# Attention and two MLPs on one core: one weight rounding and the first gated group of the second MLP change places in their queues

## The chip, the cores and the metric

The kernel runs on one core of a Trainium2 chip. The metric is the device time of one execution in microseconds (us), lower is better. Three runs of the kernel before gave 610.55, 614.32 and 615.76 us; their median is 614.32 us.

## What is computed

Block attention, then two MLPs on its output, all in float32:

```python
x = attn(q, k, v)                                   # 2 x 8 heads, 768 tokens, 64 -> 1536 x 512
h = x @ w_in1;  g = max(h, 0) + alpha * min(h, 0);  x = g @ w_out1     # 512 -> 2048 -> 512
h = x @ w_in2
P = a0 + a1*h + a2*h**2 + a3*h**3
Q = 1 + |b0|*|h| + |b1|*h**2
out = (P / (Q + 1e-6)) @ w_out2
```

## The kernel before

Five engines run their own in-order queues: PE (TensorE, matmuls), DVE (VectorE), ACT (ScalarE), POOL (GpSimd) and SP (SyncE, which issues the DMAs). Each waits on semaphores that the others raise; a wait holds back everything behind it on the same engine.

**Splitting.** Every operand of the MLPs is held as an upper half (rounded to fp32r, written by ACT, names ending in `_hi`) and a lower half (what the rounding left, `_lo`). A product is three matmuls: hi·hi (L973), hi·lo (L974, L975). ACT writes the upper halves with one copy helper, so all of them carry L558. Lower halves of `w_out` come from POOL (L527), those of `w_in` from POOL (L522) and later DVE (L832), those of `g` from DVE (L819 first MLP, L857 second).

**First MLP.** The 1536 tokens are four chunks of 384, the hidden width 16 groups of 128: 64 steps, step i being chunk i//16, group f = i%16. In step i PE computes `hidden1(i)` (12 matmuls into PSUM bank `hid[i%2]`) and, two steps late, `output1(i-2)` (12 matmuls into four `acc` banks), with attention stages of the next chunk between them. DVE makes `g` in place in the `hid` bank (L842, L844), ACT copies it out as `g_hi` (`g1_high(i)`), DVE subtracts it for `g_lo` (`g1_low(i)`), which is the first thing in its next step. `hidden1(i)` for i of 2 and more waits for `dve_g >= i-1`, that is for `g1_low(i-2)`, because it reuses that bank.

**Start of the MLP.** Before the loop, each engine goes through a hand-written list of attention stages (`FIRST_PE`, `FIRST_ACT`, `FIRST_DVE`); WI and WO in `FIRST_ACT` are the first upper halves of `w_in` and `w_out`. Weights come in pairs of groups: the DMA for `w_out` groups 0 and 1 raises `w_out_loaded[0]`, that for 2 and 3 `w_out_loaded[1]`, that for 4 and 5 `w_out_loaded[2]`. In step i of the first chunk ACT also rounds `w_in` and `w_out` of group i+3 (`weights(0, f + 3)`). The first attention pair of the next chunk (pair 4) has its scores on PE behind `hidden1(2)` (L935), softmax on DVE (L787, then L795 to L799) and ACT (exponentials L584), transposes on PE behind `hidden1(3)` (L942), and its value product behind `output1(1)` (L963, which needs the DMAs into `vw`). In step 2 ACT does the exponentials of pair 4 behind `weights(0, 4)` of step 1.

**Second MLP.** 64 steps again. PE: `hidden2(i)` into one of four banks (`hid2` is att0, att1, hid0, hid1), `output2(i-4)` behind it; in the first two steps the last two `output1` stand there instead. `hidden2(i)` for i of 4 and more waits for `dve_g2 >= i-3`, that is `g2_low(i-4)`. The chain for one group e is: ACT `habs` and `poly` (L701, L702); DVE two steps on `poly` (L866, L868); POOL `qpart` (L548, L550); ACT Ln and Exp (L711, L714), which overwrite the bank with the reciprocal; DVE three operations that refine it and multiply (L879, L882, L885); ACT `high(e)`, the upper half of g; DVE `g2_low(e)` (L857). In step i the engines do the first half of group i, then in the order of the code `high(i-2)`, Ln and Exp of group i-1, the three DVE operations of group i-1. In step 1 the last chunk of the first MLP's result is also taken over: ACT copies four `acc` banks to `x_hi` (`chunk_done`), DVE makes `x_lo` (`chunk_low`, L826); `output2(0)` waits for it because it reuses the `acc` banks.

Of the kernel before, what the change touches and what calls it, by code (L numbers as in the profile page):

```python
# [13 lines left out]
def attention_two_mlps(nc, q, k, v, w_in1, w_out1, alpha, w_in2, w_out2, a_coef, b_coef, out):  # L14
# [39 lines left out]
    STEPS = NCH * FT  # L54
    R1, R2 = 2, 5
    LAG1, LAG2 = 2, 4
# [10 lines left out]
    KQ, KX, SC, NM, TR, PV, AV, SU, HD, WI, WO = range(11)  # L67
# [10 lines left out]

    FIRST_ACT = [(0, KQ), (1, KQ), (0, SC), (2, KQ), (1, SC), (0, SU), (0, TR), (3, KQ), (1, SU), (1, TR), (2, SC),
                 (2, SU), (0, PV), (2, TR), (3, SC), (0, WI), (3, SU), (3, TR), (1, PV), (2, PV), (1, WI), (3, PV),  # L80
                 (2, WI), (0, WO), (1, WO), (2, WO)]

    FIRST_DVE = [(0, KQ), (0, KX), (1, KQ), (1, KX), (0, SC), (1, SC), (0, NM), (2, KQ), (1, NM), (2, KX), (3, KQ),
                 (2, SC), (3, KX), (2, NM), (3, SC), (0, PV), (3, NM), (1, PV), (2, PV), (3, PV)]
# [76 lines left out]
    with ExitStack() as ctx:  # L161
# [394 lines left out]
        def _(act):  # L556
            def copy(dst, src):
                return act.activation(dst, src, ACT.Identity)  # L558
# [44 lines left out]
            def slot(c, f, n):  # L603

                for j, stage in stages(c, f, n):
                    attention(j, stage)
# [11 lines left out]
            def weights(m, f):  # L618
                w_in_high(m, f)
                w_out_high(m, f)  # L620

            def chunk_done(c, dims):

                for d in dims:
                    if d < KD - 1:
                        act.wait_ge(pe_x2, (KD - 1) * c + d + 1)
                    else:
                        act.wait_ge(pe_o, FT * (c + 1))
                    if c < 2:
                        if c == 0 and d == 0:  # L630
                            act.wait_ge(pool_vs, VG)
                        copy(y_raw[:, c, d, :], acc[d][:, 0:CH]).then_inc(act_y, 1)
                    else:
                        act.wait_ge(pe_h, FT * (c + 1))
                        copy(x_hi[:, c % 2, d, :], acc[d][:, 0:CH]).then_inc(act_x2, 1)

            def store_tile(n, t):

                i = n * TT + t
                if t < TT - 1:  # L640
                    act.wait_ge(pe_y, (TT - 1) * n + t + 1)
                else:
                    act.wait_ge(pe_o2, FT * (n + 1))
                if n:
                    act.wait_ge(out_stored[t], 16 * n)
                copy(out_sb[:, t, :], acc[i % KD][:, :]).then_inc(act_out, 1)
# [11 lines left out]
            def g1_high(i):  # L658
                act.wait_ge(dve_h, i + 1)
                copy(g1_hi[:, i % R1, :], hid[i % 2][:, 0:CH]).then_inc(act_g, 1)  # L660

            for i in range(STEPS):
                c, f = i // FT, i % FT
                if i == FT + FT // 2:
                    act.wait_ge(consts_loaded, 32)
                    act.activation(ab[:, 4:6], ab[:, 4:6], ACT.Abs).then_inc(act_ab, 1)
                    act.wait_ge(act_ab, 1)
                slot(c + 1, f, 0)
                if i < R1:
                    g1_high(i)  # L670
                if i >= FT and f == LAG1 - 1:
                    chunk_done(c - 1, (0, 1))
                slot(c + 1, f, 1)
                if i >= FT and f == LAG1 - 1:
                    chunk_done(c - 1, (2, 3))
                slot(c + 1, f, 2)
                if c == 0:

                    if f + 3 < FT:
                        weights(0, f + 3)  # L680
                if i >= LAST + LW:
                    weights(1, i - LAST - LW)
                if i >= R1:
                    act.wait_ge(pe_o, i - R1 + 1)
                    g1_high(i)

            def high(e):

                act.wait_ge(dve_gf, e + 1)
                if e >= R2:  # L690
                    act.wait_ge(pe_o2, e - R2 + 1)
                copy(g2_hi[:, e % R2, :], hid2[e % 4][:, 0:CH]).then_inc(act_g2, 1)

            for i in range(STEPS + 2):
                n, f = i // FT, i % FT
                if i < STEPS:
                    act.wait_ge(pe_h2, i + 1)
                    if i >= R3:
                        act.wait_ge(dve_gf, i - R3 + 1)
                    hb = hid2[i % 4][:, 0:CH]  # L700
                    act.activation(habs[:, i % 2, :], hb, ACT.Abs)  # L701
                    act.activation(poly[:, i % R3, :], hb, ACT.Identity, scale=ab[:, 3:4], bias=ab[:, 2:3]).then_inc(act_b, 1)  # L702
                if 2 <= i < STEPS:
                    high(i - 2)
                if i == LAG1 - 1:
                    chunk_done(NCH - 1, range(KD))
                if 1 <= i <= STEPS:

                    e = i - 1
                    act.wait_ge(pool_q, e + 1)  # L710
                    act.activation(logq[:, e % 2, :], qpart[:, e % 2, :], ACT.Ln, bias=one_eps[:, 0:1]).then_inc(act_ln, 1)  # L711
                    act.wait_ge(act_ln, e + 1)
                    act.wait_ge(dve_c2, e + 1)
                    act.activation(hid2[e % 4][:, 0:CH], logq[:, e % 2, :], ACT.Exp, scale=-1.0).then_inc(act_recip, 1)  # L714
                if i >= STEPS:
                    high(i - 2)
                if 3 <= i < 3 + LW:
                    weights(1, FT - LW + i - 3)
                if n in (1, 2) and 5 <= f < 5 + KD:

                    act.wait_ge(pe_h2, FT * n)
                    copy(x_hi[:, n - 1, f - 5, :], y_raw[:, n - 1, f - 5, :]).then_inc(act_x3, 1)
                if 1 <= n < NCH and f in (LAG2 - 1, LAG2):
                    for t in (0, 1) if f < LAG2 else (2,):
                        store_tile(n - 1, t)
# [5 lines left out]
        def _(dve):  # L731
# [103 lines left out]
            for i in range(STEPS):  # L835
                c, f = i // FT, i % FT
# [18 lines left out]
            def g2_low(e):  # L855
                dve.wait_ge(act_g2, e + 1)
                dve.tensor_tensor(g2_lo[:, e % R2, :], hid2[e % 4][:, 0:CH], g2_hi[:, e % R2, :].bitcast(F32),  # L857
                                  ALU.subtract).then_inc(dve_g2, 1)

            for i in range(STEPS + 2):  # L860
                n, f = i // FT, i % FT
                if i < STEPS:

                    dve.wait_ge(act_b, i + 1)
                    hb = hid2[i % 4][:, 0:CH]
                    dve.tensor_tensor(poly[:, i % R3, :], hb, poly[:, i % R3, :], ALU.mult).then_inc(dve_c1, 1)  # L866
                    dve.wait_ge(dve_c1, i + 1)
                    dve.scalar_tensor_tensor(out=poly[:, i % R3, :], in0=poly[:, i % R3, :], scalar=ab[:, 1:2], in1=hb,  # L868
                                             op0=ALU.add, op1=ALU.mult).then_inc(dve_c2, 1)
                if i >= 2:  # L870
                    g2_low(i - 2)
                if i == LAG1 - 1:
                    chunk_low(NCH - 1)
                if 1 <= i <= STEPS:

                    e = i - 1
                    dve.wait_ge(act_recip, e + 1)
                    nw, rc = newton[:, e % 2, :], hid2[e % 4][:, 0:CH]
                    dve.scalar_tensor_tensor(out=nw, in0=qpart[:, e % 2, :], scalar=one_eps[:, 0:1], in1=rc,  # L879
                                             op0=ALU.add, op1=ALU.mult).then_inc(dve_t, 1)  # L880
                    dve.wait_ge(dve_t, e + 1)
                    dve.scalar_tensor_tensor(out=rc, in0=nw, scalar=2.0, in1=rc, op0=ALU.subtract, op1=ALU.mult,  # L882
                                             reverse0=True).then_inc(dve_u, 1)
                    dve.wait_ge(dve_u, e + 1)
                    dve.scalar_tensor_tensor(out=rc, in0=poly[:, e % R3, :], scalar=ab[:, 0:1], in1=rc,  # L885
                                             op0=ALU.add, op1=ALU.mult).then_inc(dve_gf, 1)
                if 3 <= i < 3 + LW:
                    split_w_in(FT - LW + i - 3)
                if n in (1, 2) and 5 <= f < 5 + KD:
                    dve.wait_ge(act_x3, KD * (n - 1) + f - 4)  # L890
                    dve.tensor_tensor(x_lo[:, n - 1, f - 5, :], y_raw[:, n - 1, f - 5, :], x_hi[:, n - 1, f - 5, :].bitcast(F32),
                                      ALU.subtract).then_inc(dve_x3, 1)
# [223 lines left out]
```

## Time and profile before

| | |
|---|---|
| median of three runs | 614.32 us (610.55 to 615.76) |
| profiled execution, its own time | 614.57 us |
| its span, first to last instruction | 612.8 us |
| PE busy in the span | 601.3 us (98%) |
| DVE, ACT, POOL busy | 428.4, 298.7, 197.0 us |
| mean granted TensorE clock | 0.994 |

The profile is of one execution; times in it count from the start of its span. The execution took 1.77 us more than its span, for what lies before the first and after the last instruction. A line of a timeline gives start, duration, engine, line, operation and the names it writes and reads; the square bracket at its end is the idle time of that engine just before it and what ended it. A clock of 1.00 is 2.4 GHz, 0.50 is 1.2 GHz.

### The profile page before, as it was taken

What the parts mean: (1) busy time and instruction counts of PE and PEld (TensorE: products, weight loads), DVE (VectorE), ACT (ScalarE), POOL (GpSimd) and SP (SyncE); (2) the same over time, 40 slices, a digit from 0 to 9 for tenths busy, and PEclk for the clock granted to TensorE, in tenths of its full rate; (3) what the DMA queues carried; (4) which work ended last, traced back from release to release, by engine and by line L of the source; (5) the groups of instructions that cost most, each with busy time, mean ns of one, the idle gap of its engine ahead of it and who ended that gap; (6) DMA issues with size and microseconds to landing.
All of it is one profiled execution on the core that took longest, in us unless ns stands there. A gap on an engine that the chain in (4) does not pass through costs nothing.

```text
span 612.8 us, 10693 instructions
## 1 busy us (share of the span) xinstructions
PE 601.3 (98%) x3959; PEld 560.8 (92%) x3959; DVE 428.4 (70%) x977; ACT 298.7 (49%) x742; POOL 197.0 (32%) x221
## 2 busy tenths in 40 slices
PE   8879999999999999999999999999999999999997
PEld 7679999999999999999999898998999989989996
DVE  3856566665775656645555699878977888877875
ACT  3955543233222332223333686557665675566564
POOL 4564639200000000001223474343343443443441
PEclk9979999999999999999999999999999999999999
DMA  8999925323321122003433200001000100001001
GB/s 200 208 252 214 211 38 95 63 47 66 64 47 29 30 52 49 3 5 100 138 112 107 91 1 1 2 1 51 2 2 0 49 5 1 1 0 52 1 1 51
DMA packets 96563, 37.43 MB, mean 61 GB/s; under 512 B 70960, under 2 KB 89920, under 8 KB 96320
## 3 DMA queue, kind: packets, MB, share of 16 engines
q1 hardware_dynamic: 96512, 36.75, 25.8%
q8 instruction: 31, 0.51, 0.4%
q14 instruction: 20, 0.16, 0.1%
HBM read 32.71 MB, written 3.15 MB: 58 GB/s over the span
## 4 chain that ended last, share of the span: by engine, by line
PE 92%; SPq 5%; DVE 1%; DMA 1%; issue 1%; ACT 0%
PE acc L973 15%; PE acc L975 15%; PE acc L974 14%; PE hid L973 11%; PE hid L975 11%; PE hid L974 11%; PE att L973 4%; PE att L975 4%; PE att L974 4%; PE att L963 2%; PE att L935 2%; SPq L339 2%; PE att L942 1%; SPq L277 1%; SPq L299 1%; DMA w_out_raw<-in_moe_w_out_dram 1%
## 5 line engine op out<-in xcount | busy, mean ns | idle before, releaser
L973 PE MATMUL hid<-x_hi,w_in_hi 128*128 128x384 f32 x384 | 130.6, 340 | 3.1 <-DVE g_lo L819 3.1
L975 PE MATMUL hid<-x_hi,w_in_lo 128*128 128x384 f32 x384 | 130.3, 339 | 0.0
L974 PE MATMUL hid<-x_lo,w_in_hi 128*128 128x384 f32 x384 | 129.7, 338 | 0.0
L527 POOL TENSOR_TENSOR w_out_lo<-w_out_raw,w_out_hi 128x512 fp32r<-128x512 f32 x32 | 41.3, 1295 | 211.1 <-ACT w_out_hi L558 210.9
L558 ACT ACTIVATE g_hi<-hid 128x384 fp32r<-128x384 f32 x96 | 48.4, 504 | 91.8 <-PE acc L975 84.6
L548 POOL TENSOR_SCALAR qpart<-habs,ab 128x384 f32<-128x384 f32 x64 | 43.9, 686 | 143.0 <-ACT poly L702 142.3
L973 PE MATMUL acc<-g_hi,w_out_hi 128*128 128x384 f32 x256 | 89.5, 350 | 0.0
L974 PE MATMUL acc<-g_lo,w_out_hi 128*128 128x384 f32 x256 | 86.3, 337 | 0.0
L975 PE MATMUL acc<-g_hi,w_out_lo 128*128 128x384 f32 x256 | 86.2, 337 | 0.0
L973 PEld LDWEIGHTS hid<-x_hi,w_in_hi 128*128 128x128 f32 x384 | 72.7, 189 | 4.8 <-issue 3.4
L975 PE MATMUL acc<-w_out_hi,g_lo 128*128 128x512 f32 x192 | 76.1, 396 | 0.0
L974 PE MATMUL acc<-w_out_lo,g_hi 128*128 128x512 f32 x192 | 75.6, 394 | 0.0
L973 PE MATMUL acc<-w_out_hi,g_hi 128*128 128x512 f32 x192 | 75.5, 393 | 0.0
L974 PEld LDWEIGHTS hid<-x_lo,w_in_hi 128*128 128x128 f32 x384 | 72.7, 189 | 1.3
L975 PEld LDWEIGHTS hid<-x_hi,w_in_lo 128*128 128x128 f32 x384 | 72.6, 189 | 0.0
L842 DVE TENSOR_SCALAR g_neg<-hid,prelu_alpha 128x384 f32<-128x384 f32 x64 | 39.4, 615 | 46.2 <-PE hid L975 46.2
L819 DVE TENSOR_TENSOR g_lo<-hid,g_hi 128x384 fp32r<-128x384 f32 x64 | 35.5, 555 | 51.4 <-ACT g_hi L558 50.6
L550 POOL TENSOR_TENSOR qpart<-qpart,habs 128x384 f32<-128x384 f32 x64 | 65.8, 1029 | 5.3
L973 PEld LDWEIGHTS acc<-g_hi,w_out_hi 128*128 128x128 f32 x256 | 48.2, 188 | 2.8 <-issue 2.0
L974 PEld LDWEIGHTS acc<-g_lo,w_out_hi 128*128 128x128 f32 x256 | 48.2, 188 | 0.0
L975 PEld LDWEIGHTS acc<-g_hi,w_out_lo 128*128 128x128 f32 x256 | 48.1, 188 | 0.0
L584 ACT ACTIVATE att<-att,nmax 128x120 f32<-128x120 f32 x78 | 24.6, 367 | 46.9 <-DVE nmax L787 46.9
(162 smaller groups left out, 1133.3 us busy)
## 6 DMA issues: line engine op xcount, KB each, us to landing
w_in_raw<-in_moe_w_in_dram SPq DMA_DIRECT2D x32, 256.0 KB, 4.2
w_out_raw<-in_moe_w_out_dram SPq DMA_DIRECT2D x16, 512.0 KB, 4.4
vw<-in_v_dram SPq DMA_DIRECT2D x32, 120.0 KB, 5.8
out_dram<-out_sb SPq DMA_DIRECT2D x12, 256.0 KB, 2.0
q_raw<-in_q_dram SPq DMA_DIRECT2D x48, 48.0 KB, 2.2
k_raw<-in_k_dram SPq DMA_DIRECT2D x44, 52.0 KB, 2.2
vs_raw<-in_v_dram SPq DMA_DIRECT2D x2, 768.0 KB, 7.3
k_raw<-in_k_dram SPq DMA_DIRECT2D x20, 48.0 KB, 2.1
```

Of the source, the lines that this page charges most:

```text
L339: sp.dma_start(vw0[0:KW, 1:UNITS, h, :], windows_of(0, h, 0)).then_inc(v0_loaded[p], 16)
L527: pool.tensor_tensor(w_out_lo[:, f, :], w_out_raw[:, f, :], w_out_hi[f][:, :].bitcast(F32), ALU.subtract).then_inc(pool_w_out, 1)
L548: pool.tensor_scalar(qpart[:, i % 2, :], habs[:, i % 2, :], ab[:, 5:6], ab[:, 4:5], ALU.mult, ALU.add).then_inc(pool_qb, 1)
L550: pool.tensor_tensor(qpart[:, i % 2, :], qpart[:, i % 2, :], habs[:, i % 2, :], ALU.mult).then_inc(pool_q, 1)
L558: return act.activation(dst, src, ACT.Identity)
L584: last = act.activation(scores_of(bk, h, n), scores_of(bk, h, n), ACT.Exp, scale=-1.0, bias=nmax[:, s, i:i + 1], accum_out=sums_of(bk, h)[ ...
L819: dve.tensor_tensor(g1_lo[:, i % R1, :], hid[i % 2][:, 0:CH], g1_hi[:, i % R1, :].bitcast(F32), ALU.subtract).then_inc(dve_g, 1)
L842: dve.tensor_scalar(g_neg[:, :], hb, 0.0, prelu_alpha[:, f:f + 1], ALU.min, ALU.mult).then_inc(dve_m, 1)
L935: last = pe.matmul(scores_of(bk, h, u // 2)[tokens, :], qt[rows, s, u * QT:(u + 1) * QT], kt[rows, s, u, :], start=True, stop=True)
L973: pe.matmul(dst, lhs[0], rhs[0], start=start, stop=False)
L974: pe.matmul(dst, lhs[0], rhs[1], start=False, stop=False)
L975: return pe.matmul(dst, lhs[1], rhs[0], start=False, stop=stop)
```

## The change

It touches ACT's and DVE's order at two places; PE, POOL and SP keep theirs.

First, the third WO leaves `FIRST_ACT`, and the same instruction is issued in step 0 of the first MLP, behind `g1_high(0)`. Second, in the second MLP group 0 is finished early: Ln, Exp and the three DVE operations of group 0 move from step 1 to step 0, `high(0)` and `g2_low(0)` from step 2 to step 1, ahead of `chunk_done` and `chunk_low`. From step 2 on the order is the old one, except that `high(0)` and `g2_low(0)` are no longer in step 2.

```diff
--- before.py
+++ after.py
@@ -78,7 +78,7 @@
 
     FIRST_ACT = [(0, KQ), (1, KQ), (0, SC), (2, KQ), (1, SC), (0, SU), (0, TR), (3, KQ), (1, SU), (1, TR), (2, SC),
                  (2, SU), (0, PV), (2, TR), (3, SC), (0, WI), (3, SU), (3, TR), (1, PV), (2, PV), (1, WI), (3, PV),
-                 (2, WI), (0, WO), (1, WO), (2, WO)]
+                 (2, WI), (0, WO), (1, WO)]
 
     FIRST_DVE = [(0, KQ), (0, KX), (1, KQ), (1, KX), (0, SC), (1, SC), (0, NM), (2, KQ), (1, NM), (2, KX), (3, KQ),
                  (2, SC), (3, KX), (2, NM), (3, SC), (0, PV), (3, NM), (1, PV), (2, PV), (3, PV)]
@@ -676,6 +676,8 @@
                 slot(c + 1, f, 2)
                 if c == 0:
 
+                    if f == 0:
+                        w_out_high(0, 2)
                     if f + 3 < FT:
                         weights(0, f + 3)
                 if i >= LAST + LW:
@@ -700,13 +702,14 @@
                     hb = hid2[i % 4][:, 0:CH]
                     act.activation(habs[:, i % 2, :], hb, ACT.Abs)
                     act.activation(poly[:, i % R3, :], hb, ACT.Identity, scale=ab[:, 3:4], bias=ab[:, 2:3]).then_inc(act_b, 1)
-                if 2 <= i < STEPS:
+                if 3 <= i < STEPS:
                     high(i - 2)
-                if i == LAG1 - 1:
+                if i == 1:
+                    high(0)
                     chunk_done(NCH - 1, range(KD))
-                if 1 <= i <= STEPS:
-
-                    e = i - 1
+                if i != 1 and i <= STEPS:
+
+                    e = max(i - 1, 0)
                     act.wait_ge(pool_q, e + 1)
                     act.activation(logq[:, e % 2, :], qpart[:, e % 2, :], ACT.Ln, bias=one_eps[:, 0:1]).then_inc(act_ln, 1)
                     act.wait_ge(act_ln, e + 1)
@@ -867,13 +870,14 @@
                     dve.wait_ge(dve_c1, i + 1)
                     dve.scalar_tensor_tensor(out=poly[:, i % R3, :], in0=poly[:, i % R3, :], scalar=ab[:, 1:2], in1=hb,
                                              op0=ALU.add, op1=ALU.mult).then_inc(dve_c2, 1)
-                if i >= 2:
+                if i >= 3:
                     g2_low(i - 2)
-                if i == LAG1 - 1:
+                if i == 1:
+                    g2_low(0)
                     chunk_low(NCH - 1)
-                if 1 <= i <= STEPS:
-
-                    e = i - 1
+                if i != 1 and i <= STEPS:
+
+                    e = max(i - 1, 0)
                     dve.wait_ge(act_recip, e + 1)
                     nw, rc = newton[:, e % 2, :], hid2[e % 4][:, 0:CH]
                     dve.scalar_tensor_tensor(out=nw, in0=qpart[:, e % 2, :], scalar=one_eps[:, 0:1], in1=rc,
```

ACT at the end of `FIRST_ACT` and in step 0 of the first MLP, before (`g1_hi` from `hid0` is `g1_high(0)`, the number directly behind `w_out_hi` and `w_in_hi` is the group, the one behind the underscore a buffer):

```order
L558 ACTIVATE w_out_hi0_72<-w_out_raw_88 128x512 [waits w_out_loaded0]
L558 ACTIVATE w_out_hi1_73<-w_out_raw_88 128x512 [waits w_out_loaded0]
L558 ACTIVATE w_out_hi2_74<-w_out_raw_88 128x512 [waits w_out_loaded1]
L558 ACTIVATE g1_hi_116<-hid0 128x384 [waits dve_h]
L558 ACTIVATE w_in_hi3_54<-w_in_raw_67 128x512 [waits pool_v0,w_in_loaded1]
L558 ACTIVATE w_out_hi3_75<-w_out_raw_88 128x512 [waits w_out_loaded1]
L558 ACTIVATE g1_hi_116<-hid1 128x384 [waits dve_h]
```

and after:

```order
L558 ACTIVATE w_out_hi0_72<-w_out_raw_88 128x512 [waits w_out_loaded0]
L558 ACTIVATE w_out_hi1_73<-w_out_raw_88 128x512 [waits w_out_loaded0]
L558 ACTIVATE g1_hi_116<-hid0 128x384 [waits dve_h]
L558 ACTIVATE w_out_hi2_74<-w_out_raw_88 128x512 [waits w_out_loaded1]
L558 ACTIVATE w_in_hi3_54<-w_in_raw_67 128x512 [waits pool_v0,w_in_loaded1]
L558 ACTIVATE w_out_hi3_75<-w_out_raw_88 128x512 [waits w_out_loaded1]
L558 ACTIVATE g1_hi_116<-hid1 128x384 [waits dve_h]
```

`g1_high(0)` now stands ahead of the copy that waits for `w_out_loaded[1]`.

ACT at the start of the second MLP, before (`att0`, `att1`, `hid0` are the banks of groups 0, 1, 2):

```order
L701 ACTIVATE habs_119<-att0 128x384 [waits pe_h2]
L702 ACTIVATE poly_118<-att0,ab_98 128x384
L701 ACTIVATE habs_119<-att1 128x384 [waits pe_h2]
L702 ACTIVATE poly_118<-att1,ab_98 128x384
L558 ACTIVATE x_hi_90<-acc0 128x384 [waits pe_h,pe_x2]
L558 ACTIVATE x_hi_90<-acc1 128x384 [waits pe_h,pe_x2]
L558 ACTIVATE x_hi_90<-acc2 128x384 [waits pe_h,pe_x2]
L558 ACTIVATE x_hi_90<-acc3 128x384 [waits pe_h,pe_o]
L711 ACTIVATE logq_121<-qpart_120,one_eps_99 128x384 [waits pool_q]
L714 ACTIVATE att0<-logq_121 128x384 [waits dve_c2,act_ln]
L701 ACTIVATE habs_119<-hid0 128x384 [waits pe_h2]
L702 ACTIVATE poly_118<-hid0,ab_98 128x384
```

and after:

```order
L703 ACTIVATE habs_119<-att0 128x384 [waits pe_h2]
L704 ACTIVATE poly_118<-att0,ab_98 128x384
L714 ACTIVATE logq_121<-qpart_120,one_eps_99 128x384 [waits pool_q]
L717 ACTIVATE att0<-logq_121 128x384 [waits dve_c2,act_ln]
L703 ACTIVATE habs_119<-att1 128x384 [waits pe_h2]
L704 ACTIVATE poly_118<-att1,ab_98 128x384
L558 ACTIVATE g2_hi_123<-att0 128x384 [waits dve_gf]
L558 ACTIVATE x_hi_90<-acc0 128x384 [waits pe_h,pe_x2]
L558 ACTIVATE x_hi_90<-acc1 128x384 [waits pe_h,pe_x2]
L558 ACTIVATE x_hi_90<-acc2 128x384 [waits pe_h,pe_x2]
L558 ACTIVATE x_hi_90<-acc3 128x384 [waits pe_h,pe_o]
L703 ACTIVATE habs_119<-hid0 128x384 [waits pe_h2]
```

Ln and Exp of group 0 moved ahead of `habs` of group 1, and `g2_hi` of group 0 ahead of the four copies to `x_hi`.

DVE at the same place, before:

```order
L866 TENSOR_TENSOR poly_118<-att0,poly_118 128x384 [waits act_b]
L868 SCALAR_TENSOR_TENSOR poly_118<-poly_118,ab_98,att0 128x384 [waits dve_c1]
L866 TENSOR_TENSOR poly_118<-att1,poly_118 128x384 [waits act_b]
L868 SCALAR_TENSOR_TENSOR poly_118<-poly_118,ab_98,att1 128x384 [waits dve_c1]
L826 TENSOR_TENSOR x_lo_91<-acc0,x_hi_90 128x384 [waits act_x2]
L826 TENSOR_TENSOR x_lo_91<-acc1,x_hi_90 128x384 [waits act_x2]
L826 TENSOR_TENSOR x_lo_91<-acc2,x_hi_90 128x384 [waits act_x2]
L826 TENSOR_TENSOR x_lo_91<-acc3,x_hi_90 128x384 [waits act_x2]
L879 SCALAR_TENSOR_TENSOR newton_122<-qpart_120,one_eps_99,att0 128x384 [waits act_recip]
L882 SCALAR_TENSOR_TENSOR att0<-newton_122,att0 128x384 [waits dve_t]
L885 SCALAR_TENSOR_TENSOR att0<-poly_118,ab_98,att0 128x384 [waits dve_u]
L866 TENSOR_TENSOR poly_118<-hid0,poly_118 128x384 [waits act_b]
```

and after:

```order
L869 TENSOR_TENSOR poly_118<-att0,poly_118 128x384 [waits act_b]
L871 SCALAR_TENSOR_TENSOR poly_118<-poly_118,ab_98,att0 128x384 [waits dve_c1]
L883 SCALAR_TENSOR_TENSOR newton_122<-qpart_120,one_eps_99,att0 128x384 [waits act_recip]
L886 SCALAR_TENSOR_TENSOR att0<-newton_122,att0 128x384 [waits dve_t]
L889 SCALAR_TENSOR_TENSOR att0<-poly_118,ab_98,att0 128x384 [waits dve_u]
L869 TENSOR_TENSOR poly_118<-att1,poly_118 128x384 [waits act_b]
L871 SCALAR_TENSOR_TENSOR poly_118<-poly_118,ab_98,att1 128x384 [waits dve_c1]
L860 TENSOR_TENSOR g2_lo_124<-att0,g2_hi_123 128x384 [waits act_g2]
L829 TENSOR_TENSOR x_lo_91<-acc0,x_hi_90 128x384 [waits act_x2]
L829 TENSOR_TENSOR x_lo_91<-acc1,x_hi_90 128x384 [waits act_x2]
L829 TENSOR_TENSOR x_lo_91<-acc2,x_hi_90 128x384 [waits act_x2]
L829 TENSOR_TENSOR x_lo_91<-acc3,x_hi_90 128x384 [waits act_x2]
```

The three operations of group 0 now stand ahead of group 1's `poly`, and `g2_lo` of group 0 (in the before of this list it stands two rows further down) ahead of the four `x_lo`.

## Rows read from the trace of the kernel before

**Rows 1.** Page: busy us, share of span, instructions.
```profile
PE 601.3 (98%) x3959; PEld 560.8 (92%) x3959; DVE 428.4 (70%) x977; ACT 298.7 (49%) x742; POOL 197.0 (32%) x221
```

**Rows 2.** Stretches: us, busy of each engine, PEclk, DMA share, GB/s.
```profile
38.00:39.00 1.00, 0.00 (x0) 0.00 (x0) 0.00 (x0) 0.88 (x2) 0.00 (x0) 0.91 1.05 286
39.00:39.80 0.80, 0.00 (x0) 0.00 (x0) 0.64 (x2) 0.80 (x3) 0.08 (x1) 0.50 0.91 279
45.60:46.00 0.40, 0.40 (x3) 0.40 (x4) 0.40 (x5) 0.00 (x0) 0.00 (x0) 0.94 0.59 51
```

**Rows 3.** Timeline of ACT and DVE around the first stall.
```profile
35.45 0.57 DVE L844 SCALAR_TENSOR_TENSOR hid<-hid,g_neg 128x384 f32<-128x384 f32 x1
...
38.12 0.63 ACT L558 ACTIVATE w_out_hi<-w_out_raw 128x512 fp32r<-128x512 f32 x1 [2.25 <-DMA w_out_raw<-in_moe_w_out_dram]
...
38.66 0.47 ACT L558 ACTIVATE g_hi<-hid 128x384 fp32r<-128x384 f32 x1
...
39.16 0.56 DVE L819 TENSOR_TENSOR g_lo<-hid,g_hi 128x384 fp32r<-128x384 f32 x1 [1.58 <-ACT g_hi L558]
```

**Rows 4.** Timeline of PE behind that stall.
```profile
39.87 0.66 PE L973 MATMUL hid<-x_hi,w_in_hi 128*128 128x384 f32 x1 [3.09 <-DVE g_lo L819]
...
47.69 0.34 PE L973 MATMUL hid<-x_hi,w_in_hi 128*128 128x384 f32 x1
...
49.80 0.82 PE L942 MATMUL att<-ident,probs 128*120 128x128 f32 x6
...
52.66 0.92 PE L963 MATMUL att<-pt,vw 120*64 120x64 f32 x24
```

**Rows 5.** Chain that ended last: the scores of the next pair.
```profile
61.11 0.78 PE att L935 x24
```

**Rows 6.** Timeline of ACT and DVE: what the softmax of pair 4 waits for.
```profile
43.08 0.63 ACT L558 ACTIVATE w_out_hi<-w_out_raw 128x512 fp32r<-128x512 f32 x1 [1.20 <-DMA w_out_raw<-in_moe_w_out_dram]
...
46.39 0.34 ACT L584 ACTIVATE att<-att,nmax 128x120 f32<-128x120 f32 x1 [2.67 <-DVE nmax L787]
...
48.78 0.53 DVE L799 TENSOR_TENSOR probs<-att,prec 128x360 f32<-128x360 f32 x1
```

**Rows 7.** Stretches at the later PE stall and behind PE's last matmul.
```profile
348.00:349.00 1.00, 0.00 (x0) 0.00 (x0) 1.00 (x2) 0.97 (x3) 0.64 (x1) 1.00 0.00 0
...
610.00:613.00 3.00, 0.00 (x0) 0.00 (x0) 0.00 (x0) 0.35 (x1) 0.00 (x0) 0.88 0.62 241
```

**Rows 8.** Timeline, start of the second MLP.
```profile
339.24 1.02 POOL L550 TENSOR_TENSOR qpart<-qpart,habs 128x384 f32<-128x384 f32 x1
...
342.48 1.64 ACT L558 ACTIVATE x_hi<-acc 128x384 fp32r<-128x384 f32 x4
...
342.62 0.56 DVE L866 TENSOR_TENSOR poly<-att,poly 128x384 f32<-128x384 f32 x1 [2.99 <-ACT poly L702]
...
343.74 1.95 DVE L826 TENSOR_TENSOR x_lo<-acc,x_hi 128x384 fp32r<-128x384 f32 x4
...
344.01 0.61 ACT L711 ACTIVATE logq<-qpart,one_eps 128x384 f32<-128x384 f32 x1
...
345.60 0.60 DVE L879 SCALAR_TENSOR_TENSOR newton<-qpart,one_eps,att 128x384 f32<-128x384 f32 x1
...
348.49 0.55 DVE L857 TENSOR_TENSOR g_lo<-att,g_hi 128x384 fp32r<-128x384 f32 x1
...
349.19 0.41 PE L973 MATMUL att<-x_hi,w_in_hi 128*128 128x384 f32 x1 [1.41 <-DVE g_lo L857]
```

**Rows 9.** Timeline: third g_lo of the second MLP and hidden2(6).
```profile
356.50 0.55 DVE L857 TENSOR_TENSOR g_lo<-hid,g_hi 128x384 fp32r<-128x384 f32 x1
...
357.63 0.34 PE L973 MATMUL hid<-x_hi,w_in_hi 128*128 128x384 f32 x1
```

**Rows 10.** Timeline of SP: the last DMAs for pair 4's value product.
```profile
43.71 2.01 SPq L359 DMA_DIRECT2D vw<-vsum  x2
```

**Rows 11.** Stretch behind that issue, columns as in rows 2.
```profile
46.00:47.00 1.00, 1.00 (x8) 1.00 (x7) 1.00 (x10) 0.61 (x5) 0.00 (x0) 1.00 0.32 62
```

## Prediction

> **What bounds the kernel now.** I read the page first: PE is busy 98% of the span [rows 1], so whatever the other engines do costs time only where PE stands still or runs at a lower clock. The list of waits, read next for PE alone, has two long ones: 3.09 us before `hidden1(2)`, ended by DVE's `g_lo` [rows 4], and 1.41 us before `hidden2(4)`, ended by DVE's `g_lo` of the second MLP [rows 8]. Both are places that the diff touches. The third view is the table of stretches with the granted clock: while PE stands in the first stall its clock falls from 1.00 to 0.50, and it is back only in the stretch from 45.6 to 46.0 [rows 2]. So the first stall costs twice, once as idle time and once as work at half clock.
>
> **The first edit.** Why does PE stand at 36.78 (39.87 less 3.09)? The reader follows it back through the timeline of ACT and DVE [rows 3]. The `g` of step 0 is ready in PSUM at 36.02 (35.45 + 0.57). ACT is free from 35.87 (38.12 less its idle 2.25), but its next instruction is the third upper half of `w_out`, whose DMA lands only at 38.1; `g_hi` stands behind it and starts at 38.66. DVE, idle from 37.58 (39.16 less 1.58), then makes `g_lo` by 39.72, and PE follows 0.15 later.
>
> *Idle time.* With `g_hi` ahead of that copy it runs from about 36.05 to 36.52 (0.47 long). DVE is the next limit: it is busy with the next pair's transposes until 37.58, then `g_lo` takes 0.56, to 38.14, and PE starts 0.15 later, at 38.29. The stall shrinks from 3.09 to 1.51: 1.58 us won. A stall remains, since DVE's work did not move.
>
> *Clock.* In rows 2 the mean of 0.91 between 38 and 39 says that the clock was full for 0.82 of that microsecond (0.82 + 0.18 x 0.5 = 0.91), so it fell at 38.8, 2.0 us after PE stopped. At the other stall, 1.41 us long, it stayed at 1.00, and behind PE's last matmul 0.88 over 3 us means that at least 2.2 us without any matmul went by at full clock [rows 7]. A stall of 1.51 is like the former, and PE works again at 38.29, before the point at which the clock fell. So I take it that the clock stays up. From 39.87 to 47.69 PE does 12 matmuls of `hidden1(2)`, 24 scores and 12 matmuls of `output1(0)` [rows 4]: 7.82 us. At full clock 12 matmuls take 2.11 (47.69 to 49.80, `hidden1(3)`), the scores 0.78 [rows 5], with 0.1 for the change between them: 5.10. The difference is 2.72 us. Bounds: 0, if the clock falls all the same and for as long, and 2.9, if nothing stands between scores and matmuls and the groups run a little tighter.
>
> *What is late next.* `hidden1(3)` would then end at 38.29 + 5.10 + 2.11 = 45.50, and behind it stand pair 4's transposes, which wait for the softmax. On ACT the exponentials stand behind the fifth upper half of `w_out`, whose DMA lands at 43.08 [rows 6]; SP's order is untouched, so this doesn't come earlier. Before, the exponentials started at 46.39 and waited for DVE; now the scores end at 38.29 + 2.11 + 0.88 = 41.3, DVE is done with its first half before 43, and ACT starts at 43.08 + 0.54 (the pace of the two copies in rows 3), at 43.62: 2.77 earlier. The second half of the probabilities, done at 49.31 before, is done at 46.54, and its transposes start at 46.69; without that wait they would start at 45.50 + 0.41 (half of 0.82). So 0.8 us is given back. Bounds: 0, if that DMA lands 0.8 us sooner, and 2, if it lands 1.2 later.
>
> *Costed at nothing.* The moved copy itself starts at 38.12 either way, since it waits for its DMA; without that cover it would be 0.5 us later, and `w_in` group 3 behind it with it, which PE needs only at 43.4. Behind it on ACT everything moves 0.4 us earlier, as `g_hi` no longer stands between. Pair 4's value product would start at 49.2 instead of 52.66 [rows 4] and needs its values: SP issues the last of them until 45.72 [rows 10], and between 46 and 47 the DMA engines are only 0.32 busy [rows 11], so little is outstanding by then. I take no wait there; the bound is 3.5 us, since the trace shows only that they were there at 52.66.
>
> First edit: 1.58 + 2.72 - 0.8 = 3.5 us.
>
> **The second edit.** Group 0's chain is now not cut by group 1. `qpart` of group 0 is done at 340.26 [rows 8]; Ln (0.61) and an Exp, taken as equally long, end at about 341.5, when DVE is idle: its idle 2.99 before 342.62 is the gap into which the three operations go. Five DVE operations from 345.60 to 348.49 took 2.89, so 0.58 each: three of them end at 343.3. ACT's `high(0)` then takes 0.5, to 343.8, while DVE does `poly` of group 1 (two, to 344.4), and `g_lo` of group 0 ends at about 345.0 instead of 349.04. PE needs it at 347.8 (349.19 less 1.41), so the stall goes with 2.8 us to spare.
>
> What pays: the four `x_hi` copies wait behind `high(0)`, and end at 343.8 + 1.64 = 345.4, 1.3 later than before; the four `x_lo` (1.95) end at 345.0 + 1.95 = 346.95. Only `output2(0)` waits for these, at 347.8 + 2.1 = 349.9: hidden by 2.9 us. Ln of group 0 makes ACT wait for POOL until 340.26; behind it stand `habs` and `poly` of group 1, which were done at 342.6 before and, at 0.5 to 0.6 each, start about when Exp ends, so nothing is held back.
>
> What is late next is DVE. It is packed from 345.6 on, and wins only the idle time that is filled: after `x_lo` it does `poly` of group 2 (two, to 348.1) and starts the three operations of group 1, 0.95 us earlier than before (349.04), while PE is 1.41 earlier. The tightest place I find is `hidden2(6)`: `g_lo` of group 2 ends at 357.05 before and would end at 356.1; PE would want it 0.15 ahead of 357.63 - 1.41 = 356.22, so at 356.07 [rows 9]. That is even: 0.0 to 0.1 lost. Bounds of this edit: 1.5 (all of it) down to 0.4 (DVE's order runs into POOL's more often and loses a microsecond in these steps). I take 1.4.
>
> **The sum.** 3.5 + 1.4 = 4.9 us off the profiled execution's own 614.57: 609.7. The median of the three runs, 614.32, lies 0.25 lower; on its scale 609.4 us, 0.8% faster.
>
> The Trainium skill (TensorE: Matmul & The Clock Gate, section "What's actually happening") says that the monitor behind the clock runs freely and isn't reset at a kernel's start. By that rule the same stall can cost the clock in one execution and not in another, here too with 1.5 us; the rows show two falls, both behind more than the remaining idle time, and one stall that kept its clock, so the trace neither shows nor excludes it.
>
> **Rivals.** (a) The clock falls all the same at 38.8. It came back some 5.8 us after PE resumed (39.87 to about 45.65), so it would be at half from 38.8 to 44.1: 5.3 us at half speed lose 2.65, but the 0.8 of the softmax is then covered. 609.4 + 1.85 = 611.3. For it: the stall remains, half as long. Against: rows 7. (b) No wait for the softmax, because the fifth `w_out` lands earlier: 608.6. For it: landings in this crowded stretch vary; against: SP's order is the same. (c) The second stall moves instead of going: DVE, or a later landing of that `w_out`, takes back most of 1.4: 610.8. For it: DVE is packed; against: the even margin above. (d) Slower than before: pair 4's values land just before 52.66. PE then stands from 49.2 to 52.66, 3.5 us, longer than the stall that was removed, the clock falls there as it did in rows 2, and what follows costs the 2.7 us of half clock again; with 1.4 won later, 614.3 + 1.3 = 615.6. It decides from a landing behind 49.2 on, and needs a stall beyond 2 us to cost the clock. For it: nothing shows the landing itself; against: rows 10 and 11.
>
> **Chances and range.** Forecast (609.4, within 0.7) 58%; (a) 10%; (b) 14%; (c) 13%; (d) 5%. The range from 607.8 to 612.0 holds all but (d) and the ends of the others. A measurement of this kernel tells about 1% from no change, here 608.2 and below, or 620.5 and above. Below 608.2 are a good third of (b), a fifth of the forecast's share (the three runs before spread over 5 us) and little else: 0.18 with both; I say 0.2. Slower by over 1% would need (d) twice: 0.02. Within 1%: 0.78.
>
> **What would show it.** Right: `hidden1(2)` starts near 38.3 with PEclk at 1.00 from 36 to 46; PE's transposes behind `hidden1(3)` wait some 0.8 us for DVE's probabilities; the value product starts near 49.2; the score matmuls of the next pair start near 57.6 instead of 61.1 and every later step keeps that lead; no PE idle before `hidden2(4)`. Wrong: PEclk 0.50 between 39 and 44; PE idle before the value product; a new PE idle before one of `hidden2(5)` to `hidden2(8)`, ended by DVE's `g_lo`; a stall in the first chunk ended by a weight's lower half from POOL.

## The result, and the profile after

The changed kernel takes 609.85 us (median of 13 runs, 608.13 to 611.52). The kernel before, run beside it, takes 613.0 (13 runs, 610.47 to 615.76). The ratio is 0.9946, 95% interval 0.993 to 0.9962: 3.3 us faster, with 2.3 to 4.3 left open. Forecast was 609.4, so the time came out 0.45 us from it; the change was forecast as 4.9 us and is 3.3. The two profiled executions differ by more, 614.57 less 609.2, 5.4 us.

The busy row of the page, after, beside [rows 1]:

```profile
PE 599.0 (99%) x3959; PEld 559.2 (92%) x3959; DVE 427.9 (70%) x977; ACT 299.0 (49%) x742; POOL 197.0 (32%) x221
```

PE is busy 2.3 us less with the same 3959 matmuls. Their number didn't change, so they took less time each; the stretches below put that down to the clock.

The timeline of PE after (start us, us, engine, line, operation, out<-in, count, idle before and what ended it), beside [rows 4, 5]:

```profile
37.12 0.34 PE L979 MATMUL hid<-x_hi,w_in_lo 128*128 128x384 f32 x1
38.56 0.41 PE L977 MATMUL hid<-x_hi,w_in_hi 128*128 128x384 f32 x1 [1.11 <-DVE g_lo L822]
...
45.90 0.82 PE L946 MATMUL att<-ident,probs 128*120 128x128 f32 x6
...
57.13 0.85 PE L939 MATMUL att<-kt,qt 64*64 64x120 f32 x24
```

The first stall is 1.11 us where it was 3.09. The transposes of pair 4 follow without idle time, and the scores of pair 5 start at 57.13 (in the timeline of before at 61.04, some hundredths ahead of the chain's figure in [rows 5]). Counted from the moment at which PE stops (37.45 here, 38.56 less 1.11; 36.78 before), the stretch to those scores is 19.7 us instead of 24.3: 4.6 us, of which 2.0 is the shorter stall. ACT after, beside [rows 3, 6]:

```profile
36.73 0.49 ACT L558 ACTIVATE g_hi<-hid 128x384 fp32r<-128x384 f32 x1 [1.11 <-DVE hid L847]
38.57 0.63 ACT L558 ACTIVATE w_out_hi<-w_out_raw 128x512 fp32r<-128x512 f32 x1 [1.34 <-DMA w_out_raw<-in_moe_w_out_dram]
...
42.25 0.63 ACT L558 ACTIVATE w_out_hi<-w_out_raw 128x512 fp32r<-128x512 f32 x1 [1.11 <-DMA w_out_raw<-in_moe_w_out_dram]
43.10 0.34 ACT L584 ACTIVATE att<-att,nmax 128x120 f32<-128x120 f32 x1 [0.22 <-DVE nmax L790]
```

`g_hi` now starts as soon as DVE has made `g`. The same transfer landed at 38.57 here. In the old order `hidden1(2)` would have started 1.75 later (in [rows 3, 4] it starts at 39.87 with a landing at 38.12), at 40.32 instead of 38.56: 1.8 us of idle time saved, as an estimate from these two rows. The exponentials start 0.22 after DVE's maximum, not behind the fifth copy, which landed at 42.25 (43.08 before). What DVE does in the stall:

```profile
37.10 0.74 DVE L755 STREAM_TRANSPOSE kt<-k_raw 128x576 f32<-128x576 f32 x1
37.76 0.19 DVE L741 COPY kt<-kmax 128x144 f32<-128x144 f32 x1
37.87 0.55 DVE L822 TENSOR_TENSOR g_lo<-hid,g_hi 128x384 fp32r<-128x384 f32 x1
```

`g_hi` is done at 37.22, and `g_lo` starts only at 37.87, behind the key transposes of the next pair. That is the stall that is left.

The granted clock (stretch, its length, busy time of PE, PEld, DVE, ACT and POOL, PEclk, DMA share, GB/s) after:

```profile
30.00:31.00 1.00, 1.00 (x24) 0.88 (x19) 0.09 (x1) 0.92 (x4) 0.19 (x1) 0.59 1.14 312
31.00:32.00 1.00, 1.00 (x19) 0.96 (x21) 0.99 (x2) 0.97 (x2) 0.00 (x0) 0.50 1.19 210
...
38.00:40.00 2.00, 1.44 (x8) 1.47 (x9) 1.51 (x3) 1.43 (x3) 0.20 (x1) 1.00 1.06 290
40.00:42.00 2.00, 2.00 (x32) 1.59 (x31) 1.31 (x3) 1.14 (x3) 2.00 (x2) 1.00 1.02 344
```

Behind the stall the clock stayed at 1.00, which takes some 2.6 us off. But it was at half (1.2 of 2.4 GHz) from 30.2 to 33.6, seven microseconds ahead of the edit, where no instruction had moved. At the second half of pair 3's transposes PE was 0.76 us ahead of the execution before (29.25 against 30.01, rows in the last section); it stops 0.67 us later, so the early fall cost 1.4 us. 4.6 + 1.4 - 0.67 = 5.3, the difference of the pair.

Second MLP after, beside [rows 8] (all engines):

```profile
336.38 0.62 ACT L714 ACTIVATE logq<-qpart,one_eps 128x384 f32<-128x384 f32 x1 [1.91 <-POOL qpart L550]
...
337.56 0.61 DVE L883 SCALAR_TENSOR_TENSOR newton<-qpart,one_eps,att 128x384 f32<-128x384 f32 x1 [1.85 <-ACT att L717]
...
339.86 1.63 ACT L558 ACTIVATE x_hi<-acc 128x384 fp32r<-128x384 f32 x4
...
340.46 0.55 DVE L860 TENSOR_TENSOR g_lo<-att,g_hi 128x384 fp32r<-128x384 f32 x1
...
343.70 0.33 PE L977 MATMUL att<-x_hi,w_in_hi 128*128 128x384 f32 x1
```

`newton` runs in the gap in which DVE used to wait, `g_lo` of group 0 is done at 341.01, and `hidden2(4)` starts at 343.70 with no idle time: 2.7 us to spare, by the prediction's steps 2.8. From pair 5's scores to the end of the span it is 550.4 us (607.5 less 57.13) instead of 551.8 (612.8 less 61.04): 1.4 won.

So the profiled pair agrees with each step but the softmax's 0.8, which isn't there, and the medians say that only 3.3 of its 5.4 us are usual. The experiments ask where the rest is.

### The profile page after: what moved, and what is told of

The parts are those of the page before. It is cut to its first block, busy times and chain, and to the rows that moved or that the text cites. A ratio compares the mean times of both kernels' runs of the same rounds, so it can differ in the third digit from the quotient of the medians.

```text
span 607.5 us, 10693 instructions
## 1 busy us (share of the span) xinstructions
PE 599.0 (99%) x3959; PEld 559.2 (92%) x3959; DVE 427.9 (70%) x977; ACT 299.0 (49%) x742; POOL 197.0 (32%) x221
## 3 DMA queue, kind: packets, MB, share of 16 engines
HBM read 32.71 MB, written 3.15 MB: 59 GB/s over the span
## 4 chain that ended last, share of the span: by engine, by line
PE 96%; DVE 2%; ACT 1%; issue 0%; POOL 0%; POOLq 0%; DVEq 0%
PE acc L977 15%; PE acc L979 15%; PE acc L978 15%; PE hid L977 11%; PE hid L979 11%; PE hid L978 11%; PE att L977 4%; PE att L979 4%; PE att L978 4%; PE att L967 2%; PE att L939 2%; PE att L946 1%; PE att L910 1%; PE acc L1064 1%; ACT acc L584 0%; PE acc L967 0%
```

## The experiments

Theory at the start: the change wins idle time (about 1.6 us), clock (2.7) and the second stall (1.4), and gives a part back to pair 4's softmax. Rivals: the clock term belongs to the profiled execution and not to the median; the time is given back by a later wait (softmax, values). All runs have the kernel before timed beside them; the changed kernel's own time is from the batch of the result, so its variants are compared with it by their ratios to before.

**One edit at a time.** `e1_first_only` keeps only the first, `e2_second_only` only the second:

```diff
# e1_first_only
-                  (2, WI), (0, WO), (1, WO), (2, WO)]
+                  (2, WI), (0, WO), (1, WO)]
...
+                    if f == 0:
+                        w_out_high(0, 2)
```

```diff
# e2_second_only, ACT's part (DVE's likewise)
-                if 2 <= i < STEPS:
+                if 3 <= i < STEPS:
...
-                if i == LAG1 - 1:
+                if i == 1:
+                    high(0)
...
-                if 1 <= i <= STEPS:
+                if i != 1 and i <= STEPS:
...
-                    e = i - 1
+                    e = max(i - 1, 0)
```

> Only the first edit: ACT's third upper half of w_out behind the first upper half of g; the second MLP as before. Theory (both edits win, and the clock's cost of the first stall is what differs from execution to execution): before hidden1(2) PE idles 1.1 to 1.5 us instead of 3.1, before hidden2(4) 1.4 us as before; 1.4 us of the change's gain is missing, so some 611.3 us where before has 613.0 and the change 609.9. Rival (the first edit wins little on the median, since before often keeps its clock in that stall): 612.5 or more.

> Only the second edit: group 0 of the second MLP finished early; the start of the first MLP as before. Theory: PE idles 3.1 us before hidden1(2) as before, and 0 before hidden2(4); 1.4 us faster than before, 611.6 us. Rival (the stall moves to a later g_lo, since DVE is packed): within 0.4 us of before, and PE idle before one of hidden2(5) to hidden2(8).

Measured, first edit: 611.72 us (12 runs) against 612.02, ratio 0.9979 [0.9962, 0.9995]. Second edit: 611.75 (11 runs; one execution of 1501.88 us is left out of the comparison), ratio 0.9991 [0.9975, 1.0006]. PE in the profile of the first edit alone:

```profile
38.83 0.41 PE L975 MATMUL hid<-x_hi,w_in_hi 128*128 128x384 f32 x1 [1.11 <-DVE g_lo L821]
...
49.94 0.92 PE L965 MATMUL att<-pt,vw 120*64 120x64 f32 x24 [0.65 <-DMA vw<-vsum]
...
346.48 0.41 PE L975 MATMUL att<-x_hi,w_in_hi 128*128 128x384 f32 x1 [1.40 <-DVE g_lo L859]
```

and of the second alone:

```profile
40.85 0.66 PE L975 MATMUL hid<-x_hi,w_in_hi 128*128 128x384 f32 x1 [3.43 <-DVE g_lo L820]
```

Each edit acts on its own stall alone: the first shortens the one before `hidden1(2)` to 1.11 us, the second ends the one before `hidden2(4)` (PE has no idle time there in its profile). In the second of the three rows pair 4's values come 0.65 us late: the mechanism of rival (d) exists, at a fifth of its price. By the medians the first edit is worth 1.3 us [0.3, 2.3] and the second 0.6 [-0.4, 1.5]; they add up to less than the 3.3 of both, within their intervals. The predicted 3.5 us for the first edit lies outside its own. The second edit's 0.6 isn't clear of noise; its 1.4 rests on the profiles.

**The clock, held by extra matmuls.** Extra 128x128 multiplications of the identity, whose results are overwritten, fill the stall in the old order (`e3_before_fill`, 16 of them) and in the new (`e4_after_fill`, 9). They add work on PE.

```diff
# e3_before_fill (e4_after_fill: the changed kernel with the same lines and range(5))
-    RUN_UP = {(0, KQ): 5, (0, KX): 3, (1, SC): 4, (0, AV): 3}
+    RUN_UP = {(0, KQ): 5, (0, KX): 3, (1, SC): 4, (0, AV): 3, (3, TR): 4}
...
+                if i == 2:
+                    for _ in range(12):
+                        pe.matmul(acc[2][:, 0:P], ident[:, :], ident[:, :], start=True, stop=True)
```

> The kernel before with extra matmuls on PE (128x128 with the identity on both sides, into a PSUM bank that is free then): 4 ahead of pair 3's transposes and 12 ahead of hidden1(2), which only fill idle time. Theory (clock): the granted clock stays at 1.00 from 24 to 50 us, hidden1(2) starts where it did, and 2.7 us of half-clock work are gone in the executions that had it: about 610.3 us, with a narrower spread than the 5 us of before. Rival (the clock costs little, the spread comes from DMAs): 613 us and the same spread.

> The changed kernel with the same extra matmuls, 4 ahead of pair 3's transposes and 5 ahead of hidden1(2). Theory: the changed kernel's profile shows the clock falling at 30.2 us behind pair 3's transposes, so filling that idle time wins what this costs there, some 1.2 us: about 608.5 us, narrower. The distance to the kernel before with extra matmuls is then idle time alone: 1.6 + 1.4 = 3.0 us. Rival (the clock in that stretch costs nothing on the path): 609.9 us.

Measured: 612.91 (12 runs), ratio 1.0008 [0.9991, 1.0025]; and 609.36 (9 runs), ratio 0.9946 [0.9925, 0.9966]. PE in the profile of the former:

```profile
36.09 2.84 PE L1073 MATMUL acc<-ident 128*128 128x128 f32 x24
...
41.27 0.85 PE L935 MATMUL att<-kt,qt 64*64 64x120 f32 x24
...
57.58 0.85 PE L935 MATMUL att<-kt,qt 64*64 64x120 f32 x24
```

PE hardly stands in the stall, and the mean granted clock is 0.997 to 1.000 in all twelve runs. In this profile the clock's cost shows as predicted: from PE's stop to pair 5's scores it is 21.5 us (57.58 less 36.09), where before has 24.3 with a stall about as long. But this is the fastest of the twelve executions (611.15), and the median doesn't fall. That isn't proof that the clock costs nothing: the fill takes 2.84 us in every execution, also where the stall would be shorter, and at a mean clock of 1.000 the filled kernel (nine runs, median 612.84) is 1.2 us slower than the kernel before (611.62, table below). Between the two kernels with a held clock (mean 1.000: 612.84, and eight runs at 609.34) the difference is 3.5 us, as much as the change wins, with no clock term in it but with fills of 2.84 and 1.28 us; so it is not shown that idle time alone makes it. The ratio of `e4_after_fill` is that of the changed kernel: filling the early idle time as well wins nothing that shows.

In the profile of `e4_after_fill` DVE waits for pair 4's keys, and PE stands 1.31 us behind its extra matmuls:

```profile
36.78 0.78 DVE L755 STREAM_TRANSPOSE kt<-k_raw 128x576 f32<-128x576 f32 x1 [1.19 <-DMA k_raw<-in_k_dram]
```

So in the changed kernel too a landing, that of the keys, can hold `g_lo`.

A smaller fill in the old order (`e5_before_fill6`, `range(6)` for `range(12)`) asked whether a little is enough:

> The kernel before with 4 extra matmuls ahead of pair 3's transposes and only 6 ahead of hidden1(2), 1.4 us of PE work, so that a stall of 1.5 us or more isn't made longer and the clock is held. Theory (the clock costs 2.7 us only in the minority of executions whose mean clock is 0.994 or lower, 9 to 11 of 32): mean clock 1.000 or 0.999 in nearly all executions, the executions above 614 us gone, the median some 0.5 to 1 us below before. Rival (the prediction's term holds for the usual execution): 2.7 us below before.

Measured: 613.59 (12 runs), ratio 1.0002 [0.9983, 1.0021]. So the fill didn't lower the median, against its theory. In its profile the transfer of `w_out` landed at 39.08, PE stood 3.15 us behind the extra matmuls, and the clock fell late, between 40 and 42:

```profile
38.00:40.00 2.00, 0.00 (x0) 0.00 (x0) 0.83 (x2) 0.92 (x3) 0.00 (x0) 1.00 1.19 282
40.00:42.00 2.00, 1.18 (x5) 1.21 (x6) 1.65 (x3) 1.29 (x4) 1.32 (x2) 0.80 0.81 261
42.00:44.00 2.00, 2.00 (x8) 2.00 (x7) 0.56 (x1) 1.32 (x3) 2.00 (x2) 0.50 1.10 358
```

**What the kernel before does from run to run.** The runs of it beside the experiments, 78 in three batches, each with its mean granted clock, bear on the rival:

```
mean clock     runs   median us
1.000           19    611.62
0.996, 0.997    23    611.47
0.993, 0.994    31    613.38
0.991            5    615.53
```

The profiled execution of before, at 0.994, belongs to the 36 of 78 with 0.994 or less. Against the other 42, whose median is 611.61, the changed kernel's 609.85 (from the batch of the result) is 1.8 us faster; against the 36, at 613.64, it is 3.8. For the 13 runs of the changed kernel the clock makes no such difference: 610.23 at 0.999 and 1.000 (seven runs), 609.44 at 0.996 and 0.997 (four), 610.74 at 0.994 (two). So as much time at half clock as in the profiled execution is found in somewhat under half of the executions. Where it lies isn't shown, and 0.996 or 0.997 doesn't mean that the stall kept its clock: the profiles of `e5_before_fill6` and `e9_before_wout_first` (below) lost it there and have 0.997. Only the 19 at 1.000 surely kept it. Nor is the lower clock always the slower run: `e2_second_only`, with the old first stall, has 8 of its 11 executions at 0.994, with a median of 611.49, and 3 at 0.997, with 611.84.

**The stall that is left.** `e6_after_kq_later` moves DVE's query and key transposes of pair 4 behind `g_lo`; `e7_after_values_first` lets SP load pair 4's values ahead of the fourth pair of weight groups (6 and 7); `e8_after_both` does both, all on top of the change.

```diff
# e6_after_kq_later, DVE
+                if i == 1:
+                    slot(c + 1, 0, 2)
...
-                slot(c + 1, f, 2)
+                if i:
+                    slot(c + 1, f, 2)
```

```diff
# e7_after_values_first, SP: load_w(0, 3) moves behind the line that loads pair 4's values
-            load_w(0, 3)
...
+            load_w(0, 3)
```

> The changed kernel with DVE's transposes of pair 4's keys and queries moved behind the first lower half of g, into the next step. Theory (the remaining stall before hidden1(2) is DVE's queue alone, and what it costs is given back at the softmax or the values of pair 4): the stall falls from 1.1 to 1.3 us to about 0.3, PE idles some 0.7 us more in front of pair 4's transposes or value product, the time within 0.5 us of the changed kernel, 609.5. Rival (the stall is still the path): 1.0 us faster, 608.8.

> The changed kernel with SP issuing pair 4's values ahead of the weights of groups 6 and 7 instead of behind them. Theory (in a part of the executions the value product of pair 4 waits for these DMAs, as the run with the first edit alone showed with 0.65 us): no PE wait for values, 0.3 to 0.7 us faster than the changed kernel, 609.3. Rival (that wait is an accident of one profile, or the weights behind them become late): same time or slower.

> The two edits of the last two runs together, on the changed kernel. Theory (each is held back by the other: the values and the softmax take what the shorter stall gives): 1 to 1.5 us faster than the changed kernel, 608.5; the softmax of pair 4 is then what PE waits for. Rival (the softmax alone takes it all): within 0.5 us of the changed kernel.

Measured: 610.6 (8 runs), ratio 0.996 [0.9941, 0.9978]; 610.32 (9 runs), 0.9949 [0.9931, 0.9966]; 610.22 (7 runs), 0.9951 [0.993, 0.9972]. None differs from the changed kernel (0.9946 [0.993, 0.9962]) beyond these intervals, which are about 1 us wide to either side; the gains of 0.3 to 0.7 and of 1 to 1.5 us that were expected of the last two aren't seen. PE in the profile of `e8_after_both`:

```profile
38.23 0.41 PE L980 MATMUL hid<-x_hi,w_in_hi 128*128 128x384 f32 x1 [0.50 <-DVE g_lo L822]
40.48 0.85 PE L942 MATMUL att<-kt,qt 64*64 64x120 f32 x24
...
46.34 0.55 PE L949 MATMUL att<-ident,probs 128*120 128x128 f32 x3 [0.61 <-DVE probs L802]
47.28 0.55 PE L949 MATMUL att<-ident,probs 128*120 128x128 f32 x3 [0.39 <-DVE probs L802]
```

The stall shrinks from 1.11 to 0.50, and the transposes wait 1.00 us for DVE's probabilities, which they didn't after the change alone. The 0.6 is given back at the softmax, as the prediction's third step had it for the change itself. From PE's stop to pair 5's scores `e6_after_kq_later` needs 19.7 us, as the changed kernel does.

**Where the landing is early.** `e9_before_wout_first` is the old order with SP issuing the second pair of `w_out` groups (2 and 3) ahead of pair 4's keys; `e10_after_wout_first` does the same to the changed kernel.

```diff
# SP, both kernels: load_keys(4) moves behind the line that loads w_out pair (0, 1)
-            load_keys(4)
...
+            load_keys(4)
```

> The kernel before with SP issuing the second pair of w_out (groups 2 and 3) ahead of pair 4's keys and queries instead of behind them; the engines' order as before. Theory (the first stall is the landing of that DMA and nothing else): ACT doesn't wait for w_out group 2, PE idles 1.1 us before hidden1(2), or what the keys' later landing adds through DVE, and the time is that of the first edit alone, 1.3 us or more below before. Rival (the keys land so much later that DVE holds g_lo as long): stall 2.5 us or more, and no gain.

> The changed kernel with the same order of SP. Theory (what is left before hidden1(2) is DVE's queue, and the softmax of pair 4 waits for the next pair of w_out): the same time as the changed kernel within 0.5 us; a later landing of the keys shows as a wait of DVE for k_raw. Rival (ACT's wait at w_out group 2 still holds the path through groups 3 and 4): 1 us faster.

Measured: 612.34 (12 runs), ratio 0.9993 [0.9964, 1.0022]; 610.45 (12 runs), 0.9962 [0.9937, 0.9987], the changed kernel's time within the intervals. In the former `g_hi` runs at 36.02, with no wait for `w_out`, and the stall only changes its owner, since DVE now waits for the keys, about as the rival had it:

```profile
37.14 0.78 DVE L752 STREAM_TRANSPOSE kt<-k_raw 128x576 f32<-128x576 f32 x1 [0.67 <-DMA k_raw<-in_k_dram]
```

PE stands 2.43 us and the clock falls. In the latter DVE waits 0.52 us for the queries and 1.18 for the keys, PE stands longer, and the clock stays. The stretches of `e9_before_wout_first`:

```profile
38.00:40.00 2.00, 0.82 (x3) 0.85 (x4) 1.97 (x4) 0.00 (x0) 1.70 (x2) 0.68 1.02 321
40.00:42.00 2.00, 2.00 (x8) 2.00 (x7) 0.72 (x2) 1.53 (x3) 0.72 (x1) 0.50 1.05 322
```

of `e10_after_wout_first`:

```profile
38.00:40.00 2.00, 0.00 (x0) 0.00 (x0) 1.45 (x4) 0.35 (x1) 2.00 (x3) 1.00 1.07 269
40.00:42.00 2.00, 1.94 (x11) 1.97 (x12) 1.41 (x3) 0.93 (x2) 0.58 (x1) 1.00 0.94 239
```

and PE behind the latter's stall:

```profile
40.06 0.41 PE L977 MATMUL hid<-x_hi,w_in_hi 128*128 128x384 f32 x1 [3.03 <-DVE g_lo L822]
```

3.03 us without a matmul kept the clock at 1.00; 2.43 us lost it, and so did 3.09 in [rows 2, 4].

## Why the prediction was right, and its clock term wrong

**The bound and the cause of the first stall: right.** `g_hi` starts 0.03 after `g`, and DVE's queue is the next limit, as said.

**Idle term, 1.58: a little small.** The stall left is 1.11, not 1.51, in three profiles (after, `e1_first_only`, `e7_after_values_first`). DVE's copy ahead of `g_lo` took 0.19 where it took 0.50 before, which is most of the difference. Why stays open: the copy took 0.19 in `e5_before_fill6` and 0.72 in `e9_before_wout_first` too. The term also takes pair 4's keys as landed, which they weren't in the profile of `e4_after_fill`. Between the two executions 2.0 are gained, by the landing of the one after 1.8.

**Clock term, 2.72: the step that failed.** As arithmetic on a profiled execution it holds: from `hidden1(2)` to pair 5's scores it is 21.2 us before (61.04 less 39.87) and 18.6 after (57.13 less 38.56), 2.6 less. As a term of the median it doesn't. It was read from one execution, 2.0 us above the median of the 78 later ones, and "a stall of 1.51 is like the former" made the length of the stall decide. The runs show that length doesn't decide alone, and that so long a loss isn't usual: 42 of 78 executions of the old kernel have a mean clock of 0.996 or more. Of 3.3 us, 1.4 are the second edit by the profiles, so the first is worth 1.9 at the median; measured alone it is 1.3 [0.3, 2.3]. Either is about its idle term, where 3.5 were predicted. How much of the clock is in the median stays open: the kernels with a held clock differ by as much as the change wins, but by unequal fills; and the median of the 78, 612.56, lies 0.95 above that of the 42, which would leave the clock up to about 1 us if the lower clock were the only difference between them. That the forecast of the time is still near has a second reason: the three runs that it started from had a median of 614.32, while that of the 78 later ones is 612.56. The start was 1.8 too high and the gain 1.6 too large; that the two cancel is luck.

The Trainium skill (TensorE: Matmul & The Clock Gate, section "What's actually happening") says that the monitor runs freely and isn't reset at a kernel's start. By that rule the same idle time can cost the clock in one execution and not in another. The prediction left this open; these traces agree with it: 3.03 us kept the clock, 2.43 us lost it.

**Softmax, 0.8 given back: not seen in the profile of after**, since the fifth `w_out` landed 0.8 us sooner, the lower bound that the prediction named. It is there as soon as the stall is cut further: 0.4 us in `e6_after_kq_later`, 1.0 in `e8_after_both`.

**Second edit, 1.4: right.** In each of the seven profiled kernels that have it the stretch from pair 5's scores to the end is 550.3 to 550.4 us, and 551.8 to 551.9 in the five that don't. In the after profile `hidden2(6)` starts with no idle time, so the even margin held.

**The rivals.** (a) didn't come about in any profile: the clock stayed in the changed kernel's own stall and in those of the five variants that keep the first edit and SP's loading of `w_out`. Two of the changed kernel's 13 executions have a mean clock of 0.994, more than the early fall of its profile (0.997) explains, so single executions may still lose it there. (b), no softmax wait, is what the profile after shows, at 609.2 against 608.6. (c) isn't seen in any profile; the median of `e2_second_only` alone would not exclude it. (d) is there in little: values late by 0.65 us in `e1_first_only`, none in the profile after.

**Still open.** Why the executions of one kernel spread over 5 us was read from profiles only: PE's stop before the stall lies between 35.7 and 39.0 over the profiles, and the landing of the third `w_out` group, where it is seen, between 36.8 and 39.8, so the old order's stall (landing + 1.75 less the stop) would be 2.0 to 4.6 us, as an estimate. The stretch behind pair 5's scores is the same in all of them, so the spread lies ahead of it. That fits a first edit worth little in some executions and several us in others, but the unprofiled runs don't show their landings.

## What to carry to other kernels

A term of the clock that is read from one profiled execution is a term of that execution: ask first, from the mean granted clock of the other runs, how many of them had it, and start from a median of more than three. When an instruction that waits for a DMA stands ahead of one that the busiest engine waits for, moving it behind is worth the idle time that isn't covered by the next engine's queue, and here this was worked out to some 0.4 us. When the next limits (here softmax, values and keys) lie within a microsecond of each other, the following edits win little: four reorderings of the changed kernel measured the same within about 1 us.

## What the runs showed of the hardware that was not expected

The clock fell at a place that no edit had touched. PE's transposes of pair 3, before:

```profile
29.08 0.54 PE L942 MATMUL acc<-ident,probs 128*120 128x128 f32 x3 [1.21 <-DVE probs L799]
30.01 0.54 PE L942 MATMUL acc<-ident,probs 128*120 128x128 f32 x3 [0.39 <-DVE probs L799]
```

and after:

```profile
28.32 0.54 PE L946 MATMUL acc<-ident,probs 128*120 128x128 f32 x3 [1.21 <-DVE probs L802]
29.25 0.54 PE L946 MATMUL acc<-ident,probs 128*120 128x128 f32 x3 [0.39 <-DVE probs L802]
```

The same 1.21 and 0.39 us of idle time kept 1.00 in one execution, and were followed by 3.4 us at half in the other. How busy PE was doesn't tell them apart either: between 24 and 30 it was busy 4.16 us in `e1_first_only`, where the clock fell as in after, and in `e6_after_kq_later`, where it stayed. That early fall costs the old order nothing that shows (611.47 us at a mean clock of 0.996 and 0.997, 611.62 at 1.000), if it is that fall which these means show; a later stop of PE would leave less to wait for `w_out`. This was not tried. The other thing is the spread of one transfer: the third `w_out` group landed at 36.78 in `e6_after_kq_later` and at 39.08 in `e5_before_fill6`, 2.3 us apart, with the same order of transfers on SP.
